# Attention, gated MLP and mixer on one core: value products as two 64-column tiles, and new instruction orders

**Profile.** How to read it: one execution, slowest core, us unless ns; L and a number is a source line. 1 busy time by engine, 2 the same in 40 slices (tenths; PEclk the granted TensorE clock), 3 DMA queues, 4 the chain that set the end, 5 groups by cost and what they waited for, 6 DMA issues and landing times.

```text
span 651.0 us, 10969 instructions
## 1 busy us (share of the span) xinstructions
PE 634.1 (97%) x3603; PEld 569.8 (88%) x3603; DVE 450.7 (69%) x1091; ACT 302.9 (47%) x742; POOL 141.9 (22%) x238
## 2 busy tenths in 40 slices
PE   8999998899989999899999999999999999999997
PEld 7899987789978799787998888988898889889886
DVE  5988995687876787956575666776756775755534
ACT  6865464433484244752437334453334454343331
POOL 4551445431135302254106700000000000000000
PEclk9999998899999999999999999999999999999999
DMA  8748144387343873346431165252344332422412
GB/s 214 222 89 189 48 135 122 92 172 126 101 125 111 179 131 94 110 112 185 81 108 48 64 136 169 70 181 75 105 145 143 119 108 65 160 67 65 161 34 98
DMA packets 191320, 77.46 MB, mean 119 GB/s; under 512 B 127520, under 2 KB 177248, under 8 KB 191264
## 3 DMA queue, kind: packets, MB, share of 16 engines
q1 hardware_dynamic: 191264, 76.76, 44.1%
HBM read 55.49 MB, written 21.23 MB: 118 GB/s over the span
## 4 chain that ended last, share of the span: by engine, by line
PE 83%; DVE 7%; issue 2%; SPq 2%; ACT 2%; DMA 2%; POOL 1%; DVEq 0%; POOLq 0%; ACTq 0%
PE ps L1386 63%; PE ps L1497 10%; PE ps L1466 4%; PE ps L1436 3%; SPq L531 2%; DVE att L1067 1%; ACT att L823 1%; DVE att L1050 1%; DMA prob_blocks<-att 1%; POOL att L724 1%; DVE att L1096 1%; DMA att<-prob_blocks 1%; PE ps L1446 1%; DVE arena L1199 1%; DVE arena L1114 1%
## 5 line engine op out<-in xcount | busy, mean ns | idle before, releaser
L1386 PE MATMUL ps<-arena 128*128 128x512 f32 (+3 forms) x1788 | 382.0, 365 | 0.0
L1386 PEld LDWEIGHTS ps<-arena 128*128 128x128 f32 (+1 forms) x1788 | 308.1, 187 | 41.8
L1386 PE MATMUL ps<-att_r,arena 128*128 128x384 f32 x504 | 101.3, 336 | 0.0
L1386 PEld LDWEIGHTS ps<-att_r,arena 128*128 128x128 f32 x504 | 90.3, 188 | 7.6 <-issue 0.2
L1497 PE MATMUL ps<-arena 128*128 128x288 f32 (+1 forms) x560 | 90.5, 319 | 2.2 <-DVE arena L1208 2.2
L1497 PEld LDWEIGHTS ps<-arena 128*128 128x128 f32 x560 | 81.5, 190 | 7.0 <-DVE arena L1208 2.6
L724 POOL TENSOR_SCALAR att<-att,rinv 128x128 f32<-128x128 f32 x144 | 53.3, 389 | 111.6 <-DVE rinv L1078 111.5
L823 ACT ACTIVATE att<-att,nmax 128x128 f32<-128x128 f32 x144 | 56.0, 390 | 28.1 <-DVE nmax L1067 27.6
L948 ACT ACTIVATE xT<-ps 128x384 f32<-128x384 f32 x54 | 26.5, 491 | 55.0 <-PE ps L1386 55.0
L1466 PE MATMUL ps<-att 128*128 128x128 f32 x288 | 38.0, 278 | 8.2 <-ACT xT L833 3.4
L1259 DVE TENSOR_TENSOR arena<-front,arena 128x1792 fp32r<-128x1792 f32 x16 | 32.4, 2025 | 19.6 <-ACT arena L940 19.5
(11 more groups left out here) (124 smaller groups left out, 695.1 us busy)
## 6 DMA issues: line engine op xcount, KB each, us to landing
front<-in_moe_w_ch_dram SPq DMA_DIRECT2D x18, 512.0 KB, 4.8
prob_blocks<-att SPq DMA_DIRECT2D x27, 256.0 KB, 2.2
att<-prob_blocks SPq DMA_DIRECT2D x108, 64.0 KB, 2.0
front<-in_moe_w_ch_dram SPq DMA_DIRECT2D x18, 256.0 KB, 2.8
front<-in_moe_w_ch_dram SPq DMA_DIRECT2D x36, 128.0 KB, 3.3
early<-u_rows SPq DMA_DIRECT2D x18, 256.0 KB, 4.9
att<-in_v_dram SPq DMA_DIRECT2D x16, 256.0 KB, 3.3
u_rows<-uy SPq DMA_DIRECT2D x16, 256.0 KB, 2.7
```

Source lines behind the costliest of these rows:

```text
L1386: ins = pe.matmul(dst, w[a], x[c], start=first and n == 0, stop=last and n == 2, skip_group_check=True)
```

**Old kernel.**

| | before |
|---|---|
| time, median of 3 runs | 651.08 us (649.78 to 652.08) |
| the profiled execution's own time | 652.83 us |
| its span | 651.0 us |
| TensorE products busy | 634.1 us (97%) |
| TensorE weight loads busy | 569.8 us (88%) |
| VectorE busy | 450.7 us (69%) |
| ScalarE busy | 302.9 us (47%) |
| GpSimd busy | 141.9 us (22%) |
| mean granted TensorE clock | 0.995 |
| data moved | 77.46 MB, 119 GB/s |

**Task.**

```python
# attention, head_dim 64, window 64
scores = scale * np.matmul(q, k.transpose(0, 1, 3, 2))
mask = (rel >= 0) & (rel < 64)                 # rel = query position - key position
attn = softmax(np.where(mask, scores, -1e9))
x = np.matmul(attn, v)                         # (B, H, S, D), then to (B, S, H * D)
...
# gated MLP
h = np.maximum(x @ w_in, 0.0)
u, v = h[..., :512], h[..., 512:]
v_n = (v - mean(v)) / np.sqrt(var(v) + 1e-06)
v_s = np.einsum('ts,bsd->btd', w_spatial, v_n) + b_spatial[None, :, None]
x = (u * v_s) @ w_out
...
# mixer
h = np.maximum(x.transpose(0, 2, 1) @ w_tok1, 0.0) @ w_tok2
u = x + h.transpose(0, 2, 1)
out = u + np.maximum(u @ w_ch1, 0.0) @ w_ch2
```

**Change tried.** Two things change. In `values`, a pair's one product with 128 weight columns and 128 moving columns becomes two products, one per head, each with that head's 64 value columns as weights and its 64 probability columns as moving data, over all 128 keys. Head 0 of a pair writes output partitions 0 to 63 and head 1 partitions 64 to 127, at the same places that `values_out` read before. The view of the probabilities (`keys`) is cut by head; what lies in memory is the same. And the item lists of all engines get a new order; most moves are of one to three places. The lists of the first and last stretch of ScalarE, VectorE and GpSimd and the DMA queue's list change in the same manner and are left out here.

```diff
--- before
+++ after
     PROLOGUE_PE = (
-        "Q0 K0 Q1 S0 K1 S1 S2 K2 S3 T0 Q2 T1 S4 V0 T2 S5 Q3 K3 V1 S6 T3 Z4 S7 V2 S8 V3 w0 T4 w1 w2 v0 T5 V4 + w3 "
-        "v1 V5 T6 + T7 V6 w4 v2 + u00 + u10 + T8 V7 u20 + V8 u30 + v3 + v4 + u01 + w5 u11 + u21 + u31 +").split()
+        "Q0 K0 Q1 S0 K1 S1 S2 K2 S3 T0 Q2 T1 V0 T2 S4 Q3 K3 S5 V1 S6 T3 Z4 S7 V2 S8 V3 w0 T4 w1 w2 v0 T5 + V4 v1 "
+        "w3 V5 T6 + V6 w4 T7 v2 + u00 + u10 + T8 V7 u20 + V8 u30 + v3 + v4 + u01 + u11 w5 + u21 + u31 +").split()
     FIRST_PE = (
-        "g00 + g10 S0 + g20 + S1 S2 g30 + g01 S3 + g11 + g21 + g31 + y0 V0 S4 S5 + y1 + y2 V1 S6 + V2 y3 + y4 + "
-        "V3 S7 a0 a1 V4 S8 a2 a3 v0 a4 + V5 V6 b0 b1 v1 + b2 V7 v2 V8 + b3 b4 v3 + v4 + u00 + u10 + u20 + u30 + "
+        "g00 + g10 S0 + g20 + S1 S2 g30 + S3 g01 + g11 + g21 + g31 S4 + V0 y0 + S5 y1 + V1 S6 y2 + V2 y3 + y4 + "
+        "S7 a0 a1 V3 V4 S8 a2 a3 v0 + a4 V5 V6 b0 b1 v1 + b2 V7 v2 V8 + b3 b4 v3 + v4 + u00 + u10 + u20 + u30 + "
         "u01 + u11 + u21 + u31 +").split()
     LOOP_PE = (
-        "g00 S0 S1 + g10 + S2 S3 g20 + g30 + g01 + g11 + g21 + g31 + y0 S4 V0 V1 + y1 + S5 V2 y2 S6 + y3 + S7 V3 "
-        "y4 + S8 V4 a0 a1 a2 a3 v0 a4 V5 V6 + v1 + b0 b1 V7 V8 b2 b3 b4 v2 + v3 + v4 + u00 + u10 + u20 + u30 + "
+        "S0 S1 g00 + g10 + S2 S3 g20 + g30 + g01 + g11 + g21 + g31 + y0 S4 V0 V1 + y1 + S5 y2 S6 V2 + y3 + S7 V3 "
+        "y4 + S8 V4 a0 a1 a2 a3 a4 v0 V5 V6 + v1 + b0 b1 V7 b2 b3 V8 b4 v2 + v3 + v4 + u00 + u10 + u20 + u30 + "
         "u01 + u11 + u21 + u31 +").split()
     EPILOGUE_PE = (
-        "g00 + g10 + g20 + g30 + g01 + g11 + g21 + g31 + y0 + y1 + y2 + y3 + y4 + a0 a1 a2 a3 a4 P0 P1 b0 P2 b1 "
-        "P3 P4 b2 P5 b3 P6 b4").split()
+        "g00 + g10 + g20 + g30 + g01 + g11 + g21 + g31 + y0 + y1 + y2 + y3 + y4 a0 + a1 a2 a3 a4 P0 P1 b0 P2 b1 "
+        "P3 P4 b2 b3 P5 P6 b4").split()
...
     LOOP_ACT = (
-        "e0 e1 gh00 gh10 e2 gh20 gh30 gh01 gh11 e3 e4 gh21 yc0 th0 gh31 o0 o1 yc1 th1 e5 o2 yc2 th2 e6 yc3 th3 "
-        "o3 e7 yt4 th4 o4 e8 ah0 o5 o6 ah1 vr0 vr1 o7 vh0 o8 vr2 vh1 vt4 vh2 vr3 uu00 vr4 uu10 vh3 uu20 uu30 vh4 "
+        "e0 e1 gh00 gh10 e2 gh20 gh30 gh01 gh11 e3 e4 yc0 th0 gh21 gh31 o0 o1 yc1 th1 o2 e5 yc2 th2 e6 yc3 th3 "
+        "o3 e7 yt4 th4 o4 e8 ah0 o5 o6 ah1 vr0 vr1 o7 vh0 o8 vr2 vh1 vh2 vr3 uu00 vt4 vr4 uu10 vh3 uu20 uu30 vh4 "
         "uu01 uu11 uu21 uu31").split()
...
     LOOP_DVE = (
-        "qt0 qt1 qt2 m0 qt3 m1 qt4 r0 m2 r1 pt0 sa00 sm00 sa10 qt5 gl00 sm10 pt1 sa20 gl10 sa30 sm20 sm30 gl20 "
-        "sa01 gl30 r2 sm01 sa11 m3 sm11 gl01 pt2 sa21 gl11 sa31 m4 r3 sm21 qt6 sm31 vo1 pt3 gl21 gl31 r4 tl0 m5 "
-        "qt7 pt4 vo2 tl1 r5 m6 qt8 tl2 m7 pt5 r6 tl3 pt6 m8 vo3 ys4 r7 tl4 r8 pt7 pt8 al0 al1 vs0 vn0 te0 te1 "
-        "vo4 vs1 te2 te3 vl0 te4 ut0 ut1 vs2 vn1 vn2 ut2 vl1 kt0 vl2 va4 vs3 kt1 vn3 vs4 ut3 ut4 vn4 vl3 vl4").split()
+        "qt0 qt1 qt2 m0 qt3 m1 qt4 r0 m2 r1 pt0 sa00 sa10 qt5 sm00 gl00 sm10 pt1 sa20 gl10 sa30 sm20 sm30 gl20 "
+        "sa01 gl30 r2 sm01 gl01 sa11 m3 sm11 pt2 gl11 sa21 sa31 m4 r3 sm21 qt6 sm31 vo1 pt3 gl21 tl0 r4 gl31 qt7 "
+        "m5 pt4 vo2 tl1 r5 m6 qt8 tl2 m7 pt5 r6 tl3 pt6 m8 ys4 vo3 r7 tl4 r8 pt7 pt8 al0 al1 vs0 vn0 vo4 te0 te1 "
+        "vs1 te2 te3 vl0 te4 ut0 ut1 vs2 vn1 ut2 vn2 vl1 kt0 vl2 va4 vs3 kt1 vn3 vs4 ut3 ut4 vn4 vl3 vl4").split()
...
     LOOP_POOL = (
-        "n0 n1 n2 n3 n4 n5 xh0 n6 xl0 n7 xh1 n8 xl1 xh2 rs0 xl2 rs1 xh3 xl3 xh4 xl4 rs2 rs3 rs4").split()
+        "n0 n1 n2 n3 n4 n5 xh0 n6 xl0 n7 xh1 n8 xl1 rs0 xh2 rs1 xl2 xh3 xl3 xh4 xl4 rs2 rs3 rs4").split()
...
@@ -1458,13 +1458,14 @@
                 apart(pe)
                 if b == 0:
                     pe.wait_ge(*use_free("T", b, blk))
-                    keys = pT[:, g % 2, :].rearrange("k (p n) -> k p n", p=PAIRS)
+                    keys = pT[:, g % 2, :].rearrange("k (p h q) -> k p h q", p=PAIRS, h=2)
                 else:
                     pe.wait_ge(prob_back[g % 2], 64 * back_count(g))
-                    keys = pT[:, g % 2, :].rearrange("k (i p r) -> k p i r", i=4, p=PAIRS)
+                    keys = pT[:, g % 2, :].rearrange("k (h i p r) -> k p h i r", h=2, i=2, p=PAIRS)
                 for p in range(PAIRS):
-                    ins = pe.matmul(tp[:, bank, P * p:P * (p + 1)], window[:, P * p:P * (p + 1)],
-                                    keys[:, p], start=True, stop=True)
+                    for h in range(2):
+                        c = slice(P * p + h * D, P * p + (h + 1) * D)
+                        ins = pe.matmul(tp[h * D:(h + 1) * D, bank, c], window[:, c], keys[:, p, h], start=True, stop=True)
                 ins.then_inc(tp_full, 1)
 
             def take_acc(u):
```

More of the change, by code:

```diff
@@ L70, in bass_attention_gmlp_mixer_kernel @@
-        "P3 P4 b2 P5 b3 P6 b4").split()
+        "g00 + g10 + g20 + g30 + g01 + g11 + g21 + g31 + y0 + y1 + y2 + y3 + y4 a0 + a1 a2 a3 a4 P0 P1 b0 P2 b1 "
+        "P3 P4 b2 b3 P5 P6 b4").split()
     PROLOGUE_ACT = (
-        "qe0 qe1 e0 e1 e2 qe2 e3 o0 qe3 e4 o1 xh0 ze4 e5 o2 e6 o3 wh0 wh1 xh1 e7 o4 wh2 o5 vr0 xh2 vr1 wh3 o6 e8 "
+        "qe0 qe1 e0 e1 e2 qe2 e3 o0 qe3 e4 o1 xh0 ze4 e5 o2 e6 o3 wh0 wh1 xh1 wh2 e7 o4 o5 vr0 xh2 vr1 wh3 o6 e8 "
         "wh4 vh0 uu00 o7 xh3 vr2 o8 xh4 uu10 uu20 vh1 vr3 uu30 vh2 vt4 vr4 wh5 uu01 vh3 vh4 uu11 uu21 uu31").split()
@@ L74, in bass_attention_gmlp_mixer_kernel @@
     FIRST_ACT = (
-        "gh00 e0 gh10 e1 e2 gh20 gh30 e3 gh01 gh11 o0 gh21 gh31 e4 yc0 th0 e5 o1 yc1 th1 yc2 th2 e6 o2 yc3 th3 "
-        "yt4 o3 th4 e7 o4 e8 ah0 ah1 o5 o6 vr0 vr1 o7 vh0 o8 vr2 vh1 vr3 vt4 vh2 vr4 vh3 uu00 uu10 uu20 vh4 uu30 "
+        "gh00 e0 gh10 e1 e2 gh20 gh30 e3 gh01 gh11 o0 gh21 gh31 e4 o1 yc0 th0 e5 yc1 th1 yc2 th2 o2 e6 yc3 yt4 "
+        "th3 o3 e7 th4 o4 e8 ah0 ah1 o5 o6 vr0 vr1 o7 o8 vh0 vr2 vh1 vt4 vh2 vr3 vr4 vh3 uu00 uu10 uu20 uu30 vh4 "
         "uu01 uu11 uu21 uu31").split()
@@ L82, in bass_attention_gmlp_mixer_kernel @@
     EPILOGUE_ACT = (
-        "gh00 gh10 gh20 gh30 ae0 gh01 xe0 gh11 xe1 gh21 gh31 xe2 yc0 th0 xe3 yc1 th1 xe4 yc2 th2 xe5 yc3 th3 we0 "
-        "yt4 th4 ae1 xe6 ah0 ah1 pc0 he0 pc1 pc2 he1 he2 he3").split()
+        "gh00 gh10 gh20 gh30 xe0 ae0 gh01 gh11 xe1 gh21 gh31 xe2 yc0 th0 xe3 yc1 th1 xe4 yc2 we0 th2 yc3 th3 xe5 "
+        "yt4 ae1 th4 xe6 ah0 ah1 pc0 he0 pc1 pc2 he1 he2 he3").split()
     PROLOGUE_DVE = (
-        "ke0 m0 ke1 m1 r0 m2 ke2 r1 c0 r2 m3 c1 vo1 hv0 hv1 r3 c2 m4 ke3 hv2 hv3 m5 r4 c3 m6 lv0 lv2 vo2 xl0 r5 "
@@ L87, in bass_attention_gmlp_mixer_kernel @@
-        "m7 r6 c4 wl0 wl1 xl1 vo3 hu0 c5 r7 m8 hu1 c6 wl2 xl2 hu2 wl3 c7 hu3 vs0 r8 vs1 wl4 vn0 vo4 c8 vl0 kt0 "
-        "xl3 vn1 vs2 xl4 vl1 vn2 kt1 vl2 va4 vs3 vs4 vn3 wl5 vn4 vl3 vl4").split()
+        "ke0 m0 ke1 m1 r0 m2 ke2 r1 c0 r2 m3 c1 vo1 hv0 c2 r3 hv1 m4 ke3 m5 hv2 hv3 r4 c3 m6 lv0 lv2 r5 xl0 vo2 "
+        "c4 m7 r6 wl0 wl1 xl1 vo3 hu0 c5 r7 m8 hu1 c6 wl2 xl2 hu2 wl3 c7 hu3 vs0 r8 vs1 wl4 vo4 vn0 c8 vl0 kt0 "
+        "xl3 vn1 vs2 xl4 vn2 kt1 vl1 vl2 va4 vs3 vs4 vn3 wl5 vn4 vl3 vl4").split()
@@ L89, in bass_attention_gmlp_mixer_kernel @@
     FIRST_DVE = (
[4 rows of a table removed]
[4 rows of a table added]
         "vn3 vs4 kt0 vn4 vl3 ut3 ut4 kt1 vl4").split()
     LOOP_DVE = (
[3 rows of a table removed]
-        "vo4 vs1 te2 te3 vl0 te4 ut0 ut1 vs2 vn1 vn2 ut2 vl1 kt0 vl2 va4 vs3 kt1 vn3 vs4 ut3 ut4 vn4 vl3 vl4").split()
[3 rows of a table added]
+        "vs1 te2 te3 vl0 te4 ut0 ut1 vs2 vn1 ut2 vn2 vl1 kt0 vl2 va4 vs3 kt1 vn3 vs4 ut3 ut4 vn4 vl3 vl4").split()
     EPILOGUE_DVE = (
-        "sa00 sm00 gl00 sa10 sm10 gl10 sa20 sm20 sa30 gl20 as0 sm30 xs0 gl30 sa01 sa11 sm01 gl01 sm11 sa21 gl11 "
-        "sa31 xs1 sm21 sm31 xs2 gl21 gl31 as1 tl0 xs3 tl1 tl2 tl3 ys4 tl4 al0 al1 cs0 te0 te1 dh0 te2 cs1 dh1 "
@@ L103, in bass_attention_gmlp_mixer_kernel @@
-        "te3 dh2 cs2 te4 dh3 ut0 ut1 ut2 ut3 ut4").split()
+        "sa00 sm00 gl00 sa10 sm10 gl10 sa20 sm20 gl20 sa30 sm30 gl30 as0 xs0 sa01 sa11 sm01 xs1 gl01 sm11 gl11 "
+        "sa21 sa31 sm21 sm31 xs2 gl21 gl31 as1 tl0 xs3 tl1 tl2 tl3 ys4 tl4 al0 al1 cs0 te0 dh0 te1 cs1 te2 dh1 "
+        "te3 dh2 cs2 ut0 te4 dh3 ut1 ut2 ut3 ut4").split()
     PROLOGUE_POOL = (
-        "n0 n1 n2 lv1 n3 lv3 n4 n5 n6 lu0 n7 lu1 lu2 lu3 rs0 n8 rs1 rs2 rs3 rs4").split()
+        "n0 n1 n2 n3 lv1 lv3 n4 n5 n6 lu0 n7 lu1 lu2 lu3 rs0 n8 rs1 rs2 rs3 rs4").split()
@@ L106, in bass_attention_gmlp_mixer_kernel @@
     FIRST_POOL = (
-        "lo0 lo1 n0 lo2 n1 n2 lo3 n3 n4 la0 la1 la2 n5 n6 xh0 xh1 lb0 xl0 xl1 lb1 n7 n8 rs0 xh2 xl2 rs1 xh3 xl3 "
-        "xh4 xl4 rs2 rs3 rs4").split()
+        "lo0 lo1 n0 lo2 n1 n2 lo3 n3 n4 la0 la1 la2 n5 n6 xh0 lb0 xh1 xl0 xl1 lb1 n7 n8 xh2 rs0 xl2 xh3 xl3 xh4 "
+        "rs1 xl4 rs2 rs3 rs4").split()
     LOOP_POOL = (
-        "n0 n1 n2 n3 n4 n5 xh0 n6 xl0 n7 xh1 n8 xl1 xh2 rs0 xl2 rs1 xh3 xl3 xh4 xl4 rs2 rs3 rs4").split()
+        "n0 n1 n2 n3 n4 n5 xh0 n6 xl0 n7 xh1 n8 xl1 rs0 xh2 rs1 xl2 xh3 xl3 xh4 xl4 rs2 rs3 rs4").split()
```

(2 more changed lines are left out.)

**Forecast.** The prediction took TensorE to bound the kernel at about 651 us; 14 us less TensorE time from the half-wide value products, about three quarters kept (10 us), and zero for the orders gave 641 us, range 633 to 653.

**Outcome.** The kernel needs nearly the same time, 0.37% less.

| | before | after |
|---|---|---|
| median of 20 runs each, side by side | 652.23 us | 649.2 us (645.95 to 651.86) |
| ratio | | 0.9963, 95% interval 0.9951 to 0.9976 |
| the profiled execution's own time, its span | 652.83, 651.0 us | 648.09, 646.2 us |

The kernel became 0.37% faster, 2.4 us by the ratio.

The account below looks back on a forecast made before the run.

Parts of the forecast that it names:

- TensorE sets the end: Whole kernel: TensorE is busy 97% of the span and holds 83% of the chain of waits.
- Two halves run side by side: Value products: a pass in one array half runs beside one in the other, overlapping all but the ends, 0.50 us a block.
- nine slots of 55 ns: Value block: sixteen 64-column passes, about 55 ns each, overlap into about nine slots, 0.50 us in place of 0.89.
- 36 x 0.39 = 14 us of TensorE time: Value products: 36 blocks each save 0.39 us, removing 14 us of TensorE time.
- Three quarters of it arrive: Whole kernel: shorter value products meet output-bank and round-trip waits sooner, so about three quarters of the gain, 10 us, is kept.
- The orders count as zero: Item lists: the new orders move few items by a place or two, counted as zero, within 3 us either way.
- The strongest way to the other side: Value products: no overlap or costlier weight loading, say 70 ns a pass, adds 8 us, giving 659 us; chance of slower 0.16.

**Why the prediction was wrong.**

The forecast was 641 us, 10 us less; measured were 649.2 us, 2.4 us less by the ratio. The direction was right and the size was not. The forecast had the whole gain come from the half-wide products and nothing from the new orders; neither made the kernel faster by itself (ratios 1.0011 and 1.0), so the right direction was in part luck.

**The main cause of the outcome.** The half-wide products took only 5.4 us out of TensorE's busy time where the forecast had 14, because a block takes 0.62 us and not 0.50, and because the way into and out of it costs up to 0.19 us more. In the old orders none of the 5.4 us arrived. In the new orders, which by themselves moved nothing (ratio 1.0, 0.9978 to 1.0023), about 2.4 us arrived. Those orders won 10.1 us in the middle of the kernel in the trace and lost about as much at two places, 8.5 us by the medians. With only the two losses taken back, the new kernel takes 641.08 us, 1.7% less than before.

**TensorE sets the end.** Right: it stays busy for 97% of the span, and the chain that ended last is TensorE's for 83% of the span before and 78% after. But busy time that it is spared does not arrive one for one: with the halves alone it was busy 5.4 us less and the traced span was 1.3 us shorter.

**Two halves run side by side.** Right in kind: with left and right halves in turn a block of sixteen half-wide instructions takes 0.62 us, and with the same instructions sorted into all left and then all right ones 0.89 us, as the 128-column block did before. The forecast's nine slots of 55 ns gave 0.50 us; the block needs 0.12 us more.

**36 x 0.39 = 14 us of TensorE time.** This is the step that failed. The sum had no term for the passage between whole products and halves. The start of a block comes 0.09 us late, and behind it a float32 product loses another 0.1 us. With the block itself 0.12 us longer, 0.08 of the 0.39 us is left: from one block to the next, with float32 scores between them, it was 1.78 us and is 1.70. Between dense products a single block wins 0.11 us, and two blocks side by side win 0.53 us, because they pay the passage once. In the kernel before with the halves alone, TensorE's busy time fell by 5.4 us, 0.15 us a block in place of 0.39. The Trainium skill, "TensorEngine Tiling (Array Packing)", section "Key Properties", says that changing the tiling mode drains TensorE; the later starts before and behind each block agree with that. No run changed the passage alone, and dense products with 64 weight columns alternate with whole ones at 0.23 us each without any, so which products make such a passage is not shown.

**Three quarters of it arrive.** Also wrong in the old orders: with the halves alone the kernel took 652.41 us against 652.01 (ratio 1.0011, 0.9995 to 1.0028). The blocks still waited for ScalarE's copies out of their output bank, for VectorE's copies of value rows and for the round trip through DRAM, 8.4 us in all, against 7.0 us for the same three before, and a wait of 2.2 us at the start was new. In the new orders the traces with whole and with half-wide products differ by 5.6 us of busy time in the start and the middle (1.6 + 4.0), and 1.6 us came back behind the wait at the end of the gated MLP, where only the second trace has a lower clock. By the ratios 2.4 us arrived, and their intervals allow about 1 to 4.

**The orders count as zero.** The total of the orders was zero, but not because little moved. "By a place or two" hid three large effects:

- In the middle, 261.7 us fell to 251.6: 6.7 us of idle and 3.4 of busy time. The value products' wait for ScalarE's copies, 1.7 us in each of the two loop batches, is gone; so are the stop of 1.8 us for the round trip and the stretches at a granted clock of 0.70 (100 to 105 us) and 0.66 (115 to 120 us) that stood behind TensorE's stops in the kernel before. Since the orders came to nothing by the medians, the middle must be worth about what the two losses cost, 8.5 us; this is an estimate.
- At the start one load of w_spatial, two transfers of 1152 and 144 KB, was moved ahead of 256 KB of keys. TensorE waited 3.0 us for them, and behind the wait the granted clock was 0.66 of 2.4 GHz over 5 us, that is, partly at the 1.2 GHz level. With that single item moved back the kernel was 4.0 us faster (ratio 0.9902).
- At the end of the gated MLP, VectorE's subtraction L1208 took 4.53 us in place of 0.75, and TensorE waited 3.3 us. With the last segment's lists of four engines as before the kernel was 5.1 us faster (ratio 0.9885). The subtraction has both inputs in SBUF and so has GpSimd's L768, which ran from 346.41 to 350.39 us, while L1208 ran from 346.41 to 350.94. Where an input came from PSUM, VectorE was not held: in the kernel before L1208 on `ps` took 0.69 us at 351.49 us, inside GpSimd's L768 of 350.57 to 354.65 us. That the two engines exclude one another here is read from the traces: with 0.20, 1.13 and 3.98 us of GpSimd's instruction left to run, VectorE's took 0.75, 1.67 and 4.53 us, and where VectorE's began first a GpSimd division took 0.75 us in place of 0.37. No run changed GpSimd's instruction alone. The Trainium skill, "SBUF — State Buffer", section "SBUF: two separate sides", states it as a rule: a VectorE instruction with two SBUF inputs and a GpSimd instruction that reads SBUF contend for one pair of ports, and the one that starts first holds it until it ends. The rows agree in both directions.

**The strongest way to the other side.** The forecast had 659 us if halves did not overlap and loading cost more, at 70 ns an instruction. They overlap, and with the overlap taken away the kernel took 653.91 us, at about 55 ns an instruction.

What stays open: what the passage is made of, how much of the 10 us of the middle is the orders' own and how much the clock that follows the waits, which of the four lists of the last segment matters, and what the halves are worth with both losses taken back.

**What to carry to other kernels.**

Price a tiled product from start to start of its neighbours, and over a whole period, not by its own duration: the passage is paid in the items around it. Here a block alone kept about 0.1 us of the 0.27 that the overlap won, and a block in a couple kept all of it. A new order for a kernel with TensorE at 97% should be compared stretch by stretch at landmarks; here a total of nothing was the sum of about 10 us won and about as much lost. One loss came from a single load, the other from a few moves in the lists of the last segment. Keep a large GpSimd instruction with SBUF inputs away from the start of a VectorE instruction with two SBUF inputs that TensorE waits for.

**What the runs showed of the hardware.**

- Two 64-column float32 products in the left and right half of the array run side by side: 0.62 us for sixteen instructions, against 0.89 us when neighbours share a half.
- Entering and leaving such a block costs 0.09 us before it and up to 0.1 us behind it, and the block itself is 0.12 us longer than nine slots of 55 ns. Both ways are the same where the halves don't overlap. Dense 64-column products between whole ones (0.23 us each) show no such cost.
- A VectorE subtraction of 64 x 512 with both inputs in SBUF takes 0.69 us when it starts first; when a GpSimd subtraction is running it takes the rest of that one and about 0.55 us more (0.75, 1.67 and 4.53 us). The GpSimd instruction that comes second is held too: 0.75 us in place of 0.37.
- A wait of TensorE of about 3 us was followed by a lower granted clock: 0.66 in 20 to 25 us behind 3.0 us. At the channel MLP in the kernel after, twelve products took 3.63 us behind a wait of 3.3 us, and 2.27 us in the kernel before, which did not wait there. The same wait in the kernel with the new orders and whole products was not followed by it (granted 1.00 in 350 to 360 us, 2.27 us for the twelve), so the length of the wait alone does not decide.
